# Spectral filter and two gated layers: raw weights loaded earlier, token-block sums moved from GpSimd to VectorE, one low split moved behind the next merge

### What is the reference?

```python
def _attn_ref(x, filt_r, filt_i):            # x: (2, 3008, 256)
    X = np.fft.rfft(x, axis=1)
    Y = X * (filt_r + 1j * filt_i)[None, :, :]
    return np.fft.irfft(Y, n=x.shape[1], axis=1)

def _moe_ref(x, w_gate, w_val, w_out):       # 6016 tokens, 256 -> 1536 -> 256
    gate = 1.0 / (1.0 + np.exp(-(x @ w_gate)))
    return gate * (x @ w_val) @ w_out

def _moe2_ref(x, w_in, w_out):               # 256 -> 2048 -> 256
    h = x @ w_in
    g = h * (1.0 / (1.0 + np.exp(-1.702 * h)))
    return g @ w_out
```

### What does the change do?

Five things are changed. The raw loads of weight groups 2 and 3 and of feed 0 of the down weights are issued as soon as the filters are no longer read, ahead of the last piece of the spectrum's store and of `load_d(0)`; feeds 1 and 2 are loaded in steps 0 and 2. GpSimd's stores of the second entry's stage A go from steps 0-2 to steps 3-5, with pair 1's stage D and splits two steps later and the first background loads one step later (step 11). The sums of token blocks (`sum_of_x`, `sum_of_y`) run on DVE, at listed places, and some low splits move ahead of the merge. The low split of block B of a fed step goes behind `merge_c` of the next step. Two more matmuls without a use stand ahead of stage D.

```diff
--- before.py
+++ after.py
@@ -190,7 +190,7 @@
 def d_place(phase, g):
 
     p = x_target(phase)
-    at = g - 3 if phase == (1, 0) else g - 1
+    at = g - 5 if phase == (1, 0) else g - 1
     if p is None or not 0 <= at < 4:
         return None
     return 2 * p + at // 2, at % 2
@@ -201,7 +201,7 @@
     if x_target(phase) is None:
         return ()
     if phase == (1, 0):
-        return {6: (0, 1), 8: (3, 4, 2), 10: (5, 6)}.get(g, ())
+        return {8: (0, 1), 10: (3, 4, 2), 11: (5, 6)}.get(g, ())
     return {3: (0, 1), 5: (3,), 6: (4, 2), 7: (5, 6)}.get(g, ())
 
 
@@ -219,6 +219,24 @@
     if phase[0] == 1:
         return {4: (0, 1), 6: (3, 4), 8: (2, 5), 10: (6,)}.get(g, ())
     return {3: (0, 1), 5: (3,), 6: (4, 2), 7: (5, 6)}.get(g, ())
+
+
+def low_place(phase, g, late):
+
+    if phase[0] == 2:
+        return ({3: (0, 1), 6: (4,), 7: (6,)} if late else {6: (3,), 7: (2, 5)}).get(g, ())
+    if phase == (1, 0):
+        return ({8: (0, 1), 10: (3, 4, 2)} if late else {11: (5, 6)}).get(g, ())
+    return {4: (0, 1), 6: (3, 4), 8: (2, 5), 10: (6,)}.get(g, ()) if late else ()
+
+
+def sum_place(phase, g, late):
+
+    if phase[0] == 2:
+        return ({5: (4, 2), 6: (6,)} if late else {6: (5,)}).get(g, ())
+    if phase == (1, 0):
+        return ({10: (5, 6)} if late else {9: (4, 2)}).get(g, ())
+    return {2: (4, 2), 4: (5, 6)}.get(g, ()) if late else ()
 
 
 def bg_chunk(phase, g):
@@ -671,16 +689,15 @@
                 load_filt(p)
             for n in range(2):
                 load_up(n)
-            for p in range(len(C_PIECES)):
+            for p in range(len(C_PIECES) - 1):
                 store_c_early(p)
-            sp.wait_ge(c0_stored, 32 * len(C_PIECES))
-            load_d(0)
             sp.wait_ge(cross_ready, 2 * BC_CHUNKS)
             for n in range(2, UP_RING):
                 load_up(n)
             load_down(0)
-            for q in range(1, DOWN_RING - 1):
-                load_down(q)
+            store_c_early(len(C_PIECES) - 1)
+            sp.wait_ge(c0_stored, 32 * len(C_PIECES))
+            load_d(0)
             for n in range(2):
                 store_up(n)
 
@@ -715,16 +732,18 @@
                     load_up(n + UP_RING)
                 if kind(n) != "G" and fed(n) + DOWN_RING - 1 < len(FED):
                     load_down(fed(n) + DOWN_RING - 1)
-                if phase == (1, 0) and g == 1:
+                if phase == (1, 0) and g in (0, 2):
+                    load_down(g // 2 + 1)
+                if phase == (1, 0) and g == 2:
                     sp.wait_ge(c_stored, 64)
                     load_d(2)
-                if phase == (1, 0) and g == 4:
+                if phase == (1, 0) and g == 6:
                     load_d(3)
                 if phase[0] == 1 and phase[1] and g == 8 and phase[1] != 2 and phase[1] + 1 < PAIRS:
                     load_d(2 * (phase[1] + 1))
                 if phase[0] == 2 and g == 2 and x_target(phase) is not None:
                     load_d(2 * x_target(phase) + 1)
-                if phase == (1, 0) and g == 10:
+                if phase == (1, 0) and g == 11:
                     sp.wait_ge(a1_stored, 96)
                     sp.wait_ge(a1_late_stored, 32)
                     sp.wait_ge(x_ready, 14)
@@ -770,25 +789,6 @@
                 pool.wait_ge(w_partial, 3 * done + 3)
                 nc.gpsimd.tensor_tensor(raw[:, 6, :], raw[:, 2, :], raw[:, 5, :], ALU.subtract).then_inc(w_sums, 1)
 
-            def sums_of_blocks(s, w, base, done):
-
-                nc.gpsimd.tensor_tensor(s[:, 4, 0:w], s[:, 3, 0:w], s[:, 2, 0:w], ALU.subtract).then_inc(done, 1)
-                pool.wait_ge(done, base + 1)
-                nc.gpsimd.tensor_tensor(s[:, 2, 0:w], s[:, 2, 0:w], s[:, 0, 0:w], ALU.subtract).then_inc(done, 1)
-                pool.wait_ge(done, base + 2)
-                nc.gpsimd.tensor_tensor(s[:, 5, 0:w], s[:, 3, 0:w], s[:, 2, 0:w], ALU.subtract).then_inc(done, 1)
-                pool.wait_ge(done, base + 3)
-                nc.gpsimd.tensor_tensor(s[:, 6, 0:w], s[:, 1, 0:w], s[:, 5, 0:w], ALU.subtract).then_inc(done, 1)
-
-            def sums_of_x(p):
-                pool.wait_ge(x_raw, 4 * p)
-                sums_of_blocks(xs, pair_width(p), 4 * p, x_sums)
-
-            def sums_of_y(p):
-                for t in range(2):
-                    pool.wait_ge(acc_copied[t], PHASES.index((1, p)) + 1)
-                sums_of_blocks(ys, pair_width(p), 4 * p, y_sums)
-
             def store_out(p):
                 for t in range(2):
                     pool.wait_ge(acc_copied[t], PHASES.index((2, p)) + 1)
@@ -816,14 +816,10 @@
             for n, (phase, g) in enumerate(STEPS):
                 if (m := up_build_place(phase, g)) is not None:
                     sums_of_w(m)
-                if phase == (1, 0) and g < 3:
-                    store_a1(g)
-                if g == 3 - phase[0] and n >= SETS[1] and PHASES[PHASES.index(phase) - 1][0] == 1:
-                    sums_of_y(PHASES[PHASES.index(phase) - 1][1])
+                if phase == (1, 0) and 3 <= g < 6:
+                    store_a1(g - 3)
                 if g == 2 and n >= SETS[1] and PHASES[PHASES.index(phase) - 1][0] == 2:
                     store_out(PHASES[PHASES.index(phase) - 1][1])
-                if d_place(phase, g - 1) is not None and d_place(phase, g - 1)[0] % 2 == 1 and d_place(phase, g - 1)[1] == 1:
-                    sums_of_x(x_target(phase))
             pool.wait_ge(out_stored, 32 * (PAIRS - 1))
 
         @block.scalar
@@ -1161,6 +1157,23 @@
                 nc.vector.tensor_tensor(area[:, 1, i, 0:w], xs[:, i, 0:w], area[:, 0, i, 0:w].bitcast(F32),
                                         ALU.subtract).then_inc(x_ready, 1)
 
+            def sum_of_blocks(s, w, i):
+                left, right = {4: (3, 2), 2: (2, 0), 5: (3, 2), 6: (1, 5)}[i]
+                return nc.vector.tensor_tensor(s[:, i, 0:w], s[:, left, 0:w], s[:, right, 0:w], ALU.subtract)
+
+            def sum_of_x(p, i):
+
+                dve.wait_ge(x_raw, 4 * (p - 1) + 4)
+                dve.wait_ge(x_sums, 4 * p + {4: 0, 2: 1, 5: 2, 6: 3}[i])
+                sum_of_blocks(xs, pair_width(p), i).then_inc(x_sums, 1)
+
+            def sum_of_y(p, i):
+
+                for t in range(2):
+                    dve.wait_ge(acc_copied[t], PHASES.index((1, p)) + 1)
+                dve.wait_ge(y_sums, 4 * p + {4: 0, 2: 1, 5: 2, 6: 3}[i])
+                sum_of_blocks(ys, pair_width(p), i).then_inc(y_sums, 1)
+
             def low_of_y(p, i):
                 w, area = pair_width(p), area_of(2, p)
                 dve.wait_ge(y_high, 7 * p + ORDER.index(i) + 1)
@@ -1226,10 +1239,24 @@
                     low_of_w(m)
                 if (q := down_build_place(phase, g)) is not None:
                     low_of_down(q)
-                for i in x_cast_place(phase, g):
-                    low_of_x(x_target(phase), i)
-                for i in y_cast_place(phase, g):
-                    low_of_y(y_target(phase), i)
+                low_blocks(n, True)
+                sum_blocks(n, True)
+
+            def low_blocks(n, late):
+                phase, g = STEPS[n]
+                for i in low_place(phase, g, late):
+                    if x_target(phase) is not None:
+                        low_of_x(x_target(phase), i)
+                    elif y_target(phase) is not None:
+                        low_of_y(y_target(phase), i)
+
+            def sum_blocks(n, late):
+                phase, g = STEPS[n]
+                for i in sum_place(phase, g, late):
+                    if x_target(phase) is not None:
+                        sum_of_x(x_target(phase), i)
+                    elif y_target(phase) is not None:
+                        sum_of_y(y_target(phase), i)
 
             low_of_first(0)
             sum_of_first(2)
@@ -1247,7 +1274,11 @@
                     add(j)
                 if kind(n) != "G" and (m := up_build_place(phase, g)) is not None:
                     low_of_w(m)
+                low_blocks(n, False)
+                sum_blocks(n, False)
                 merge_c(n)
+                if n and kind(n - 1) != "G":
+                    low_of_gated(n - 1, BLOCK_B)
                 if n == 0:
                     low_of_first(3)
                     sum_of_first(6)
@@ -1276,7 +1307,7 @@
                     if layer == 1:
                         low_of_gated(n, BLOCK_D)
                     low_of_gated(n, BLOCK_C)
-                    low_of_gated(n, BLOCK_B)
+            low_of_gated(len(STEPS) - 1, BLOCK_B)
 
         @block.tensor
         def _(pe):
@@ -1351,7 +1382,7 @@
             for a in range(A_CHUNKS + GAP1, 2 * A_CHUNKS):
                 stage_a(a)
             pe.wait_ge(late_evac, GAP2)
-            for bank in (1, 2):
+            for bank in (1, 2, 1, 2):
                 nc.tensor.matmul(pre[:, bank, :], mat_b, flat(mats[:, 0:4, :]), start=True, stop=True)
             stage_d(1, 0)
             stage_d(0, 0)
```

### What did one profiled run look like?

The page is one execution under the profiler, slowest core; times in us unless marked ns, Lnnn a source line. Parts: engine busy times, 40 slices in busy tenths (PEclk is TensorE's granted clock), DMA queues, the critical chain, the costliest instruction groups (busy, mean ns, idle before and its releaser), DMA issues.

```text
span 1190.5 us, 15212 instructions
## 1 busy us (share of the span) xinstructions
PE 1149.6 (97%) x5026; PEld 919.5 (77%) x5026; DVE 738.0 (62%) x1151; ACT 680.2 (57%) x1205; POOL 134.8 (11%) x162
## 2 busy tenths in 40 slices
PE   7886999999999999999999999999999999999998
PEld 2354878787777888888878888888788888888887
DVE  0544676778777677666555566555567555667665
ACT  4633566566666656555645556555556654556655
POOL 0442240102411000101000012000101000100000
PEclk9978999999999999999999999999999999999999
DMA  9977657555455665543445434545443454344530
GB/s 375 369 234 239 215 188 285 196 181 178 168 201 203 229 232 195 187 134 130 156 180 177 170 124 142 179 178 172 146 137 127 171 197 163 128 147 146 182 115 34
DMA packets 64057, 217.50 MB, mean 183 GB/s; under 512 B 6300, under 2 KB 25116, under 8 KB 62872
## 3 DMA queue, kind: packets, MB, share of 16 engines
q1 hardware_dynamic: 60587, 205.29, 49.7%
q0 software_dynamic: 2528, 10.39, 2.6%
q10 hardware_dynamic: 865, 0.86, 0.3%
HBM read 172.08 MB, written 44.43 MB: 182 GB/s over the span
## 4 chain that ended last, share of the span: by engine, by line
PE 82%; DMA 7%; DVE 4%; ACT 3%; issue 3%; SPq 1%; POOL 0%; ACTq 0%; DVEq 0%; POOLq 0%
PE pre L1363 15%; PE pre L1364 15%; PE pre L1365 15%; PE acc L1363 11%; PE acc L1365 11%; PE acc L1364 11%; DMA up_scratch<-ups 2%; PE pre L1335 2%; DMA x_fg<-x_dram 2%; DMA b_main<-a_scratch 1%; DMA d_in<-c_scratch 1%; ACT ring L1001 1%; DVE pre L1189 1%; DVE sig L1213 1%; PE pre L1296 1%
## 5 line engine op out<-in xcount | busy, mean ns | idle before, releaser
L1363 PE MATMUL pre<-area,ups 128*128 128x512 f32 (+1 forms) x840 | 333.9, 397 | 19.5 <-DVE pre L1189 7.2
L1219 DVE TENSOR_TENSOR ring<-sig,ring 128x512 fp32r<-128x512 f32 (+1 forms) x336 | 233.7, 704 | 172.8 <-ACT ring L1001 166.4
L1364 PE MATMUL pre<-area,ups 128*128 128x512 f32 (+1 forms) x840 | 326.6, 389 | 0.0
L1365 PE MATMUL pre<-area,ups 128*128 128x512 f32 (+1 forms) x840 | 326.2, 388 | 0.0
L1001 ACT CAST ring<-sig 128x512 fp32r<-128x512 f32 (+1 forms) x336 | 205.0, 612 | 196.9 <-DVE sig L1213 196.9
L1363 PE MATMUL acc<-ring,downs 128*128 128x512 f32 (+1 forms) x672 | 260.5, 388 | 2.8 <-DVE ring L1219 2.5
L1365 PE MATMUL acc<-ring,downs 128*128 128x512 f32 (+1 forms) x672 | 259.6, 386 | 0.0
L1364 PE MATMUL acc<-ring,downs 128*128 128x512 f32 (+1 forms) x672 | 259.4, 386 | 0.0
L1363 PEld LDWEIGHTS pre<-area,ups 128*128 128x128 f32 x840 | 158.9, 189 | 66.4 <-DVE pre L1189 22.1
L1213 DVE TENSOR_TENSOR sig<-sig,pre 128x512 f32<-128x512 f32 (+1 forms) x252 | 167.1, 670 | 41.6 <-ACT sig L991 36.8
L991 ACT ACTIVATE sig<-pre 128x512 f32<-128x512 f32 (+1 forms) x252 | 146.4, 586 | 69.5 <-PE pre L1365 66.2
(11 more groups left out here) (100 smaller groups left out, 686.2 us busy)
## 6 DMA issues: line engine op xcount, KB each, us to landing
ups<-up_scratch SPq DMA_DIRECT2D x100, 896.0 KB, 4.6
downs<-down_scratch SPq DMA_DIRECT2D x70, 512.0 KB, 5.2
up_scratch<-ups SPq DMA_DIRECT2D x20, 896.0 KB, 3.6
x_fg<-x_dram SPq DMA_DIRECT2D x8, 1024.0 KB, 12.5
down_scratch<-downs SPq DMA_DIRECT2D x14, 512.0 KB, 4.1
filt_bg<-filt_dram SPq DMA_DIRECT2D x12, 512.0 KB, 6.2
ups_raw<-w_dram SPq DMA_DIRECT2D x20, 256.0 KB, 3.7
d_in<-c_scratch SPq DMA_DIRECT2D x16, 288.0 KB, 6.1
```

The costliest lines, as they stand in the source:

```text
L1219: nc.vector.tensor_tensor(low[:, 0:w], sig[:, pos, 0:w], high[:, 0:w].bitcast(F32), ALU.subtract).then_inc(split_ready, 1)
L1363: nc.tensor.matmul(dst, wh, h, start=start, stop=False, skip_group_check=onto)
L1364: nc.tensor.matmul(dst, wh, l, start=False, stop=False, skip_group_check=onto)
L1365: return nc.tensor.matmul(dst, wl, h, start=False, stop=stop, skip_group_check=onto)
```

### How long did it take before?

| | |
|---|---|
| median of 3 runs | 1192.73 us |
| profiled execution: time, span | 1192.53 us, 1190.5 us |
| mean granted TensorE clock | 0.989 of full speed |
| busy: PE, DVE, ACT, POOL | 1149.6, 738.0, 680.2, 134.8 us |
| PE busy in 80-90, 90-100, 100-110, 110-120 us | 7.99, 5.65, 5.84, 7.50 us of 10 each |
| granted clock in the same four | 0.51, 0.83, 1.00, 0.66 |
| DMA rate in 60-70 and in the four | 104; 269, 283, 283, 128 GB/s |
| PE busy from 120 us to the end (1070.5 us) | 1056.4 us |
| PE waits for DVE's merge (L1189) | 7.2 us in 14 waits, longest 1.5 us |
| sums of token blocks on POOL (L775 to L781) | 44 of 1.3 to 1.6 us, 63.1 us in all |

### What happened to the run time?

New time over old: 1.0101, so slower.

The changed kernel takes 1205.32 us (median of 4 runs, 1200.16 to 1208.99); the kernel before, on the same chip, 1192.61 us. The ratio is 1.0101, 95% interval 1.0052 to 1.015: slower by about 1%. The profiled execution took 1201.67 us, its span 1199.8 us.

The account below looks back on a forecast made before the run. The prediction took TensorE to bound the kernel almost everywhere, with gains mainly between 80 and 120 us. Its terms, 9.3 us at the start plus 3 for merges minus 2.5, made about 10 us: 1183 us, range 1175 to 1190.

Parts of the forecast that it names:

- The change moves three loads into 60-70 us: Start of the kernel: three loads go where DMA carries 104 GB/s; two feeds and three stores leave the 270-280 GB/s stretch.
- The rival named: Sums on DVE delay merges about 2 us per pair, background load costs 4, start gains only 5: near 1203 us; slower 0.07.
- sums on VectorE: Later steps: 44 more sums of about 0.69 us, some 30 us, on an engine 62% busy; no cost expected.
- late background load: First background load, issued one step (about 7.8 us) later, lands after its use; 2.5 us given as loss.
- First score and weight group 4: Stalls between 80 and 120 us: first-score wait goes (3.2 us), about two thirds of the fork wait behind group 4 (3.7 us).
- Merges: Later steps: merge no longer behind block B's low split, returning about 3 of the 7.2 us PE waits for it.
- The clock: After the two early stalls: about 12 slow matmuls, 0.43 us instead of 0.23, avoided with the stalls; 2.4 us.

### Why was the prediction wrong?

**The main cause.** The change was forecast to save about 10 us (1183 us, 1175 to 1190) and costs 12.7 (1205.32 us), because the raw weight loads, put ahead of the spectrum's last store in the SyncE queue, push the first stage D load behind GpSimd's bulk stores. Stage D is the last Fourier stage, which makes what the first step multiplies. Its load then takes 23.1 us instead of 6.8, and TensorE waits 18.8 us for it instead of 1.3. The kernel before with the early loads alone put in took 1207.67 us; with its stage D load alone issued 2.9 us later, 1205.48 us. The change with the stage D load put back ahead of the early loads took 1182.56 us. Two rows from the timeline of the kernel before (start, duration, what) show how narrow the order was:

```profile
66.82 0.33 SPq L610 DMA_DIRECT2D d_in<-c_scratch  x1
...
67.01 0.71 POOL L811 DMA_DIRECT2D c_scratch<-b_main  x1
```

The stage D load was issued 0.19 us ahead of the first of four stores that move 2 MB from GpSimd's queue (two of 756 KB and two of 252 KB). The timeline of the changed kernel:

```profile
64.98 0.38 SPq L614 DMA_DIRECT2D c_scratch<-b_tail  x1
...
66.41 0.70 POOL L811 DMA_DIRECT2D c_scratch<-b_main  x1
...
68.13 0.51 POOL L811 DMA_DIRECT2D c_scratch<-b_tail  x1
...
69.16 0.34 SPq L628 DMA_DIRECT2D d_in<-c_scratch  x1
```

Now it stands 2.75 us behind the first and 1.03 us behind the last. GpSimd's stores wait only for the spectrum to be computed; the stage D load also waits for the last store to land, and that took 4.16 us behind 768 KB of raw weights, against 1.68 us in the same program without them ahead. When GpSimd's stores were held until the load had landed, with the early loads kept, it took 6.54 us and the kernel 1183.15 us: their being ahead of it is what costs.

The kernel before held a sign of this. Its three loads of raw down weights were issued from 68.2 to 70.0 us, beside and behind the same stores; in the view of their tile, 60 to 100 us:

```profile
DMA to landing us min/median/max: 26.1/26.4/27.1
```

The first of them is the load for which ScalarE waits 3.01 us before the first score, the stall that the change set out to remove. Issued ahead of the stores, it took 4.5 us in the changed kernel; the stage D load had taken its place behind them.

On the page "DMA: Bandwidth & Descriptors", in its section "Issuing engines are not separate DMA queues", the Trainium skill says that DMAs from the sync, scalar and gpsimd engines run on the same 16 DMA engines and interleave whoever started them. The trace agrees as far as that GpSimd's stores slow loads issued by SyncE and ScalarE, from at most 6.8 us to 12.9 and 23.1 us for its two halves.

**The step that failed.** "The change moves three loads into 60-70 us, where the DMA carries 104 GB/s", the prediction said, and took that stretch as free: its sum has no term for the two transfers that the loads overtake. That term measured 18.8 us of TensorE's waiting against 1.3, and a first product 21.0 us later. A mean rate over 10 us does not tell what hangs on one small transfer in it. The same queue held the last piece of the spectrum's store, and all of TensorE's work from stage D on stood behind that piece. The diff showed the store and `load_d(0)` moved behind the loads; this was not followed through. The rival named was that sums on VectorE push back merges and the late background load costs 4 us. Of it only the load's part came: TensorE's waits for it grew by 4.1 us, while those for merges fell. It is not what made the loss.

**How the 9.3 us of the profiled run add up.** The stage D load lands 18.7 us later (73.6 to 92.3). The 48 small matmuls of stage D then take 10.47 us instead of 8.2 (2.3), at a granted clock of 0.50, after TensorE had been idle for 18.8 us. The first product starts 21.0 us later, 102.6 against 81.6. From there the new kernel needs 1097.2 us against 1108.9, so 11.7 us return: 9.3 remain.

**The gain was there, under other names.** With the stage D load ahead again, the change saves 10.1 us (1192.64 to 1182.56), about the forecast sum. That the totals agree is luck, for the terms differ:

- First score and weight group 4. PE waited 3.2 us for the first score and 6.0 us for forks, 5.6 of them behind weight group 4; 6.9 were forecast to go. With the stage D load ahead again these waits are 4.8 and 4.5 us, 3.4 of the latter after 130 us: nothing returns. With the loads early and GpSimd's stores held back, the first is gone and the forks' are 6.6: 2.6 us return. The early loads add nothing that the times show: 1183.15 us with them (and the stores held back) and 1182.56 without.
- Merges. The wait for them fell from 7.2 to 1.2 us in the changed kernel; about 3 were forecast.
- The late background load. TensorE's waits for its low split grew from 0.8 to 4.9 us (5.5 with the stage D load ahead again); 2.5 were forecast. The longest is 2.5 us; the other nine make 2.4, and their cause was not traced.
- The sums on VectorE. 44 of them take 29.7 us there (24 of 676 ns and 20 of 674), and the later steps show no loss: from 400 us on TensorE's listed waits are 3.9 us against 4.4 before, and PE was busy for 774.1 of 778 us from 400 to 1178 us, against 773.2. That they cost nothing fits this; the sums were not moved alone.
- The clock, of which the forecast took 2.4 us. In the page of the kernel with the stage D load ahead again, TensorE's busy time is the first figure:

```profile
PE 1139.0 (97%) x5030; PEld 918.0 (78%) x5030; DVE 749.5 (64%) x1195; ACT 680.3 (58%) x1205; POOL 72.7 (6%) x118
```

That is 10.6 us less than the 1149.6 of before, while TensorE's idle time went only from 40.9 to 39.3 us. From the first product to the end the same matmuls keep it busy for 1072.0 us instead of 1081.8, and it is idle for 27 us in both. So nearly all of the gain between these two profiled runs (12.2 us between the spans) shows as the same matmuls at the higher clock: the new kernel's mean granted clock is 0.996 against 0.989, and 1.00 in 70-80 and 80-90 us, where the kernel before had 0.81 and 0.51. Two more matmuls without a use fill the wait ahead of stage D there, and stage D keeps the higher level, with matmuls of 275 ns in the median instead of 368. That these matmuls are the reason was not tried alone. Nor does the clock tell the whole difference: two of that kernel's four runs had a mean of 0.991 and took 1184.2 and 1184.6 us, while a run of the kernel before with 0.994 took 1190.09.

**What stays open.** Why 2 MB ahead cost 16 us: at the 213 GB/s that the DMA moved on the mean from 60 to 93 us they account for about 10, by estimate. Other stores (the built weights, a part of the second entry) were in flight too, and which of them the load shared with was not tried. The four times of the changed kernel lie within 8.8 us; only one was profiled, so what differed between them is not shown.

### What carries over to other kernels?

Before a transfer is moved ahead in a queue, list what it overtakes and follow each of these to the end of the path: a small store that a critical load waits for is worth more than idle bandwidth. Look also at what other queues issue in the microseconds after a critical load; an order kept by 0.2 us is not an order, and a wait that puts the bulk behind the critical load makes it one. A gain can come as clock rather than as shorter waits, so compare busy time at equal work as well as idle time.

### What did the runs show of the hardware?

A load of 1 MB in two halves took at most 6.8 us when issued 0.19 us ahead of 2 MB of stores from another engine's queue, and 22.87 to 27.56 us for its slower half when issued 0.4 to 1.0 us behind the last of them. The other half took 12.7 to 14.5 us there. Likewise 256 KB of raw down weights took 4.5 us when issued ahead of those stores, 23.74 us when issued between the second and the last of them, and 26.1 to 27.1 us beside and behind them in the kernel before. So, for the stage D load, 2 to 3 us in the time of issue moved the landing by 19 to 23 us.
